# Block ends run chunk by chunk, x operands made tile by tile, an earlier first product and a spread Sinkhorn, in an attention and two-MoE kernel

### What is the reference?

```python
# attention in blocks of 64 keys; q, k, v are (4, 8, 576, 64)
attn = softmax of q k^T / 8 inside each block of 64 rows; out = attn v
x = out as (2304, 512)
# first stage: 8 experts, every token goes through each
logits = x @ w_gate; P = np.exp(logits - logits.max())
for _ in range(8):
    P /= P.sum(1, keepdims=True) + 1e-09
    P /= P.sum(0, keepdims=True) + 1e-09
    P *= N / E
for e in range(E):                       # w1 (8, 512, 1024), w2 (8, 1024, 512)
    out += P[:, e:e + 1] * (np.maximum(x @ w1[e], 0.0) @ w2[e])
# second stage ("maxout"): w1, w2, w3 (512, 768), w_out (768, 512)
h = np.maximum(np.maximum(x @ w1, x @ w2), x @ w3)
return h @ w_out
```

### Which lines change?

At each end of the expert stage the downs of the last two units are cut by halves of the block ("chunks") and interleaved with the turns of finished rows; for this, the last expert step holds three downs of the unit before for the lower tiles. The weights of the next unit are split ahead of that. The x operands of a maxout stage (and of the first expert stage) are made per token tile: `first_tile` makes the operands of m1 and m2 in one piece per tile, `second_tile` the rest. For the sets at the start of blocks 1 and 2 the sums stand one step earlier, and each operand follows the last product that reads its old contents. In the attention stage the first product comes at tile 8 and the weights are loaded and split earlier. The items of a Sinkhorn step are spread further apart among the products and downs. Semaphore counts are taken from the order. The core of it:

```diff
-        def expert_step(u, n):
-
-            d = [("d", n, t) for t in TILES] if n is not None else [None] * TPB
+        def first_step():
+
+            u, n = 0, 0
+            return [("m", u, 1), ("w1a", u + 1), ("m", u, 2), ("m", u, 5), ("c", u, "11"), ("w1s", u + 1), ("lo", u, "11"),
+                    ("m", u, 6), ("m", u, 3), ("c", u, "12"), ("w2", n), ("lo", u, "12"), ("m", u, 7), ("c", u, "22"),
+                    ("load1", u + 3), ("lo", u, "22"), ("m", u, 4), ("c", u, "21"), ("lo", u, "21"), ("load2", n + 2)]
+
+        def expert_step(u, tiles):
+
+            d = [tile and ("d", *tile) for tile in tiles]
             prep1 = [("w1a", u + 1)], [("w1s", u + 1)]
             prep2 = [("w2", down_after(u))]
             steps = [("m", u, 1), *prep1[0], d[0], ("m", u, 5), d[1], ("m", u, 2), ("c", u, "11"), d[2], *prep1[1], ("lo", u, "11"),
@@ -191,46 +198,65 @@
 
         def maxout_step(u, n, parts, first, last):
 
+
             d = [("d", n, TILES[p]) for p in parts] if n is not None else []
             d = [[x] for x in d] + [[]] * 2
-            prep = [("w1a", u + 1)] if u < LAST_U else []
-            prep_s = [("w1s", u + 1)] if u < LAST_U else []
+            prep = [("w1a", u + 1)] if u < LAST_U and not first else []
+            prep_s = [("w1s", u + 1)] if u < LAST_U and not first else []
...
-            steps = ([("m", u, 1)] if first else []) + [*prep, ("m", u, 5), ("m", u, 2), ("c", u, "11"), *d[0], ("m", u, 6), ("lo", u, "11"), *prep_s,
-                     ("m", u, 3), ("c", u, "12"), *d[1], *prep2, ("m", u, 7), ("lo", u, "12"), ("c", u, "22")]
-            steps += [] if last else [("m", u + 1, 1)]
+            steps = [*prep, ("m", u, 5)] + ([] if first else [("m", u, 2)]) + \
+                [("c", u, "11"), *d[0], ("m", u, 6), ("lo", u, "11"), *prep_s,
+                 ("m", u, 3), ("c", u, "12"), *d[1], *prep2, ("m", u, 7), ("lo", u, "12"), ("c", u, "22")]
+            steps += [] if last or first else [("m", u + 1, 1)]
...
+        def makes_lo(i, name):
+            if name in ("22", "T3", "21"):
+                return "pool"
+            return "pool" if name == "A" and i == 0 else "dve"
+
+        def first_tile(i, j):
+
+            return [("xh", i, "A", j)]
+
+        def second_tile(i, j):
+
+            return [("xt", i, "T1", j), ("xt", i, "T2", j), ("xh", i, "T1", j), ("xh", i, "22", j), ("xt", i, "T3", j), ("xh", i, "T2", j),
+                    ("xt", i, "T4", j), ("xh", i, "T3", j), ("xh", i, "T4", j)]
...
-        for m in range(TPC + 1, 10):
+            def stage(name, n):
+                return [(name, n)] if (0 if name == "g" else TPC) <= n < NT and (name, n) not in order else []
+            made = {"v": [x for j in range(TPC) if m - 4 == j for x in first_tile(0, j)] +
+                    [x for j in range(TPC) if m - 4 == TPC + j for x in second_tile(0, j)]}
+            return (stage("q", m), stage("e", m - 2), stage("n", m - 2), stage("v", m - 4) + (made["v"] if stage("v", m - 4) else []),
+                    stage("g", m - 5), stage("k", m), stage("t", m - 3), stage("s", m - 1))
+
+        order += [x for j in range(TPC) for x in first_tile(0, j)]
+        for m in range(TPC + 1, 8):
             for part in turn(m):
                 order += part
-            if m == 8:
+            if m == 6:
                 order += [("w1a", 0), ("w1s", 0)]
-        parts = turn(10)
-        order += parts[0] + [("xt", 0), ("xh", 0, "11")] + parts[1] + [("xh", 0, "T1")] + parts[2] + parts[3] + [("xh", 0, "21")] + parts[4] \
-            + [("xh", 0, "T2")] + parts[5] + [("xh", 0, "22"), ("xh", 0, "T3")] + parts[6] + [("xh", 0, "T4")] + parts[7]
-
-        fill = [x for s in range(EARLY_STEPS) for x in expert_step(s, s - 1 if s else None)]
+        parts = turn(8)
+        order += [("v", 4)] + second_tile(0, 1) + [("t", 5)] + parts[0] + parts[1] + parts[2] + parts[4] + [("v", 5)] + parts[5] \
+            + second_tile(0, 2) + [("m", 0, 1)] + parts[7]
+
+        fill = [x for s in range(EARLY_STEPS) for x in (expert_step(s, [(s - 1, t) for t in TILES]) if s else first_step()[1:])]
         pe_units = sum(x[0] in "md" for x in fill)
-        slots = 5 * 11
+        turns = [part for m in range(9, NT + 5) for part in turn(m)]
+        slots = sum(bool(part) and part[0][0] in "qvkts" for part in turns) - 2
...
-                extra = {2: [("gmax", 0)], 4: [("gmax", 1)], 6: [("gmax", 2)], 8: [("gmax", 3)], 11: [("gmax", 4)]}
+                extra = {2: [("gmax", 0)], 5: [("gmax", 1)], 7: [("gmax", 2)], 9: [("gmax", 3)], 11: [("gmax", 4)]}
             else:
                 it = 2 * (s - EARLY_STEPS - 1)
-                extra = {0: [("rows", it)], 2: [("cols", it)], 5: [("colsd", it)], 6: [("rows", it + 1)], 8: [("cols", it + 1)],
-                         11: [("colsd", it + 1)]}
+                extra = {0: [("rows", it)], 5: [("cols", it)], 6: [("colsd", it), ("rows", it + 1)], 11: [("cols", it + 1)],
+                         12: [("colsd", it + 1)]}
...
-                step = expert_step(u, n)
+                before = [(n, t) for t in TILES] if u else []
+                if s == UPS_E - 1:
+                    before = [None, (n, 0), None, (n, 1), None, (n, 2)]
+                step = expert_step(u, before)
...
-            n = b * DOWNS + UPS_E - 1
-            for i, t in enumerate(TILES):
-                order += [("d", n, t)] + ([("turn", b, TILES[i - 1])] if i else [])
-            order += [("turn", b, TILES[-1]), ("xt", 2 * b + 1)] + [("xh", 2 * b + 1, name) for name in XH]
+
+            n, i, u = b * DOWNS + UPS_E - 1, 2 * b + 1, b * UPS + UPS_E
+            order += [("d", n - 1, 3), ("w1a", u + 1), ("d", n, 0), ("d", n, 1), ("w1s", u + 1), ("d", n, 2), ("turn", b, 0),
+                      ("d", n - 1, 4), ("turn", b, 1), *first_tile(i, 0), ("d", n, 3), ("turn", b, 2), *first_tile(i, 1),
+                      ("d", n - 1, 5), *first_tile(i, 2), ("d", n, 4), ("turn", b, 3), ("d", n, 5), *second_tile(i, 0), ("turn", b, 4),
+                      ("m", u, 1), ("turn", b, 5), *second_tile(i, 1), ("m", u, 2), ("m", u + 1, 1), *second_tile(i, 2)]
             for g in range(QUARTS2):
                 for j in range(3):
                     u = b * UPS + UPS_E + 3 * g + j
@@ -301,22 +331,39 @@
                     step = maxout_step(u, n, (2 * j, 2 * j + 1), (g, j) == (0, 0), not more)
                     if b < NB - 1 and (g, j) == (0, 1):
                         step += [("xload", 2 * b + 2)]
+                    if b < NB - 1 and (g, j) == (QUARTS2 - 1, 1):
+                        at = [i for i, x in enumerate(step) if x[0] == "c"]
+                        for name, c in zip(("T4", "T3", "T2", "T1"), reversed(at)):
+                            step[c + 1:c + 1] = [("xt", 2 * b + 2, name, None)]
                     if b < NB - 1 and not more:
-                        mixed = []
+                        mixed, free = [], []
                         for x in step:
                             mixed.append(x)
-                            if x == ("c", u, "11"):
-                                mixed += [("xt", 2 * b + 2)]
-                        step = mixed + [("xh", 2 * b + 2, name) for name in XH]
+                            if x[0] == "m":
+                                mixed += free
+                                free = [("xh", 2 * b + 2, name, None) for name in XH if XH_PRODUCT[name] == x[2]]
+                                if x[2] == 5:
+                                    free = [("xh", 2 * b + 2, "11", None)] + free
+                        step = mixed + free
...
+        def x_source(i, name, part):
+            if name == "A":
+                return xr[:, :, columns(part)]
+            return t_block(i, name, part) if name[0] == "T" else x_block(int(name[0]), int(name[1]), part)
+
+        def x_operand(hl, name, part):
+            if name == "A":
+                return xc[:, 0:2, :, hl, columns(part)].rearrange("p a k n -> p (a k) n")
+            return xc[:, XH_PLACE[name], :, hl, columns(part)]
+
+        def x_products(name):
+            return (1, 2) if name == "A" else (XH_PRODUCT[name],)
...
+                    if m == 4:
+                        load_w1(0)
                     load_v(m)
                     if m == 5:
-                        load_w1(0)
-                    elif m == 7:
+                        load_w2(0)
+                    elif m == 6:
                         load_w1(1)
                     elif m == 8:
-                        load_w2(0)
+                        load_w1(2)
...
-            def sum_x(i):
-                b11, b12, b21, b22 = x_block(1, 1), x_block(1, 2), x_block(2, 1), x_block(2, 2)
-                t1, t2, t3, t4 = (t_sum[(i + 1) // 2 % 2][:, j] for j in range(4))
-                if i == 0:
-                    dve.wait_ge(x_copied, FIRST_TILES)
-                elif i % 2:
-                    dve.wait_ge(xr_copied, (i // 2 + 1) * TPB)
-                else:
```

(125 more changed lines are left out.)

51 lines of the change are left out of this document (21 added, 30 removed).

### What did one profiled run look like?

How to read it: one execution, slowest core, us unless ns; L and a number is a source line. 1 busy time by engine, 2 the same in 40 slices (tenths; PEclk the granted TensorE clock), 3 DMA queues, 4 the chain that set the end, 5 groups by cost and what they waited for, 6 DMA issues and landing times.

```text
span 2002.9 us, 28542 instructions
## 1 busy us (share of the span) xinstructions
PE 1911.0 (95%) x10603; PEld 1708.7 (85%) x10603; DVE 1059.3 (53%) x1689; ACT 805.2 (40%) x1425; POOL 1244.9 (62%) x1045
## 2 busy tenths in 40 slices
PE   8799899999998889999999999898999999999898
PEld 7688788888887788888888888787888888888687
DVE  3554676555555455555555555536555555555644
ACT  5543233343334434433333333444334343343442
POOL 2534456665654987665656656698666656666495
PEclk9999999999999999999999999898999999999999
DMA  9541112222221213221222212222222222222121
GB/s 201 133 122 54 53 53 74 65 73 64 64 73 54 84 58 100 68 70 63 64 74 65 73 64 64 65 83 85 65 73 73 65 64 65 73 71 66 42 64 42
DMA packets 159639, 146.54 MB, mean 73 GB/s; under 512 B 60944, under 2 KB 130064, under 8 KB 159248
## 3 DMA queue, kind: packets, MB, share of 16 engines
q1 hardware_dynamic: 159504, 144.74, 24.9%
HBM read 136.86 MB, written 7.86 MB: 72 GB/s over the span
## 4 chain that ended last, share of the span: by engine, by line
PE 87%; DVE 5%; POOL 4%; issue 2%; ACT 1%; DMA 0%; DVEq 0%; POOLq 0%; ACTq 0%
PE banks L1024 15%; PE banks L1023 14%; PE banks L1022 14%; PE banks L1001 14%; PE banks L1002 14%; PE banks L1003 13%; POOL w1c L530 1%; PE banks L921 1%; DVE h_sb L795 1%; DVE xc L751 1%; PE banks L941 1%; POOL xc L541 1%; DVE prob L854 1%; DVE acc L821 0%; POOL w1c L522 0%
## 5 line engine op out<-in xcount | busy, mean ns | idle before, releaser
L829 DVE SCALAR_TENSOR_TENSOR acc<-banks,prob,acc 128x512 f32<-128x512 f32 x516 | 387.4, 751 | 530.6 <-PE banks L1024 530.4
L1001 PE MATMUL banks<-xc,w1c 128*128 128x384 f32 x1722 | 588.6, 342 | 56.3 <-DVE xc L751 32.9
L1002 PE MATMUL banks<-xc,w1c 128*128 128x384 f32 x1722 | 584.9, 340 | 0.0
L1003 PE MATMUL banks<-xc,w1c 128*128 128x384 f32 x1722 | 581.8, 338 | 0.0
L530 POOL TENSOR_TENSOR w1c<-w_sum,w1c 128x1024 fp32r<-128x1024 f32 x123 | 295.6, 2404 | 349.1 <-ACT w1c L601 349.1
L1024 PE MATMUL banks<-w2c,h_sb 128*128 128x512 f32 x1260 | 501.7, 398 | 0.0
L1023 PE MATMUL banks<-w2c,h_sb 128*128 128x512 f32 x1260 | 499.4, 396 | 0.0
L1022 PE MATMUL banks<-w2c,h_sb 128*128 128x512 f32 x1260 | 496.1, 394 | 3.5 <-DVE h_sb L795 1.6
L647 ACT ACTIVATE h_sb<-banks 128x384 fp32r<-128x384 f32 x384 | 189.1, 492 | 722.5 <-DVE banks L765 245.1
L1001 PEld LDWEIGHTS banks<-xc,w1c 128*128 128x128 f32 x1722 | 327.5, 190 | 101.3 <-issue 42.9
L535 POOL TENSOR_TENSOR w2c<-raw,w2c 128x1024 fp32r<-128x1024 f32 x105 | 252.5, 2405 | 246.2 <-ACT w2c L607 246.2
(11 more groups left out here) (91 smaller groups left out, 1575.7 us busy)
## 6 DMA issues: line engine op xcount, KB each, us to landing
raw<-in_moe_w SPq DMA_DIRECT2D x219, 512.0 KB, 3.6
raw<-in_moe_w_out SPq DMA_DIRECT2D x9, 512.0 KB, 3.8
out<-acc SPq DMA_DIRECT2D x18, 256.0 KB, 2.0
rows_q<-in_q SPq DMA_DIRECT2D x16, 256.0 KB, 5.3
rows_k<-in_k SPq DMA_DIRECT2D x16, 256.0 KB, 5.4
rows_v<-in_v SPq DMA_DIRECT2D x16, 256.0 KB, 5.0
x_dram<-x_ring SPq DMA_DIRECT2D x12, 256.0 KB, 3.5
xr<-x_dram SPq DMA_DIRECT2D x2, 1536.0 KB, 7.0
```

Of the source, the lines that this page charges most:

```text
L829: ins = nc.vector.scalar_tensor_tensor(row, y, prob[:, m, e:e + 1], row, ALU.mult, ALU.add)
L1001: nc.tensor.matmul(dst, w_hi, xc[:, at, kt, HI, :], start=opens and kt == 0, stop=False, skip_group_check=True)
L1002: nc.tensor.matmul(dst, w_hi, xc[:, at, kt, LO, :], start=False, stop=False, skip_group_check=True)
L1003: last = nc.tensor.matmul(dst, w_lo, xc[:, at, kt, HI, :], start=False, stop=kt == 1, skip_group_check=True)
```

### How fast was the old version?

| | before |
|---|---|
| median of 3 runs | 2003.66 us (2003.52 to 2005.07) |
| profiled execution, its own time | 2005.11 us |
| span of its trace | 2002.9 us |
| PE busy | 1911.0 us (95%) |
| GpSimd (POOL) busy | 1244.9 us (62%) |
| DVE busy | 1059.3 us (53%) |
| ScalarE (ACT) busy | 805.2 us (40%) |
| mean DMA rate | 73 GB/s |

### Faster or slower?

About level: a run takes 0.25% less time than it did.

| | before | after |
|---|---|---|
| median of 15 runs | 2005.48 us (2001.60 to 2007.73) | 2000.37 us (1998.64 to 2003.86) |
| ratio to before | 1 | 0.9975, 95% interval 0.9968 to 0.9983 |
| profiled execution: its time, span | 2005.11 us, 2002.9 us | 2000.42 us, 1998.3 us |

What follows compares the result with a forecast made beforehand. TensorE was taken as the bound; block ends 27, block starts 14, Sinkhorn 7 and attention 3 us sum to 51 us, rounded down to 47 us since operand waits total only 32.9 us. Predicted 1957 us, range 1944 to 1974.

Steps and rivals of the forecast that it cites:

- What bounds it: Whole kernel: TensorE bounds it, and the change acts where TensorE stands idle or runs at the lower clock because it stood idle.
- Expert ends, 27 us forecast: Ends of the three blocks before maxout: downs, turns and products fill TensorE's gap; 9 us saved per end, 27 us for three.
- some 12 us: Block end: TensorE's gap from its last down at about 1889.3 us to the first product at 1901.93 us goes.
- 4 us of waiting per end: Block ends: waiting left over after the change, since DVE's work there stays, with GpSimd busier beside it.
- The clock behind a gap, 1 us per end forecast: Block ends: 1 us more saved per end, for the lower granted clock behind the gap of some 12 us.
- Block starts, 14 us forecast: Between blocks: earlier sums and operands following each product bring back 6 us idle and 1 us of clock, 14 us for two.
- 6 us idle: Block starts: idle time of TensorE expected back at each start, where it was busy 13.01 of 20 us.
- Sinkhorn, 7 us forecast: Sinkhorn: the column product, which waited 8.8 us for DVE, stands five TensorE units behind the rows instead of two; 7 us off.
- Attention, 3 us gain forecast: Attention stage: products from tile 8 on fill part of TensorE's gaps, earlier weight loads meet full DMA; 3 us net off.
- The forecast's way to a slower kernel: Sums and low parts at 2.49 us beside GpSimd hold block ends 11 us, earlier weight loads delay attention; about 2010 us, slower 0.02.

### Why was the prediction wrong?

The change was forecast to save 47 us and saved 5 us (ratio 0.9975, interval 0.9968 to 0.9983). The main cause lies at the three expert ends, which gave 5.2 us of the 27 us forecast: there the making of x operands on DVE, ScalarE and GpSimd sets the time, and TensorE has too little other work to cover it. With that work cut to a quarter of the columns the kernel took 1979.62 us, 21 us less than the changed kernel. The second cause is order. The change puts operand work that is not yet needed ahead of work that TensorE waits for, in queues that each engine takes in order. At the block starts, with the operands behind the last up unit again, the kernel took 1993.65 us, 7 us less. The attention stage became slower with its new order of compute and loads: with that stage put back whole the kernel took 1988.86 us, 12 us less.

**What bounds it: right.** TensorE is busy 95% of the span before and idle almost only in the stretches named (86.6 of its 91.9 us of idle time). Stretches without a change in order have the same length (282.00 and 281.99 us for units 13 to 31).

**Expert ends, 27 us forecast: 5.2 us measured.** Two terms of the sum failed. The first is the gap of "some 12 us". The forecast took product 5, at 1901.93 us, for the first product; product 1 had started at 1899.43 us, after a wait of 8.6 us. In the whole stretch TensorE was idle 12.2 us, but 2.5 us of that are two later waits for split weights, which stayed, and 1.1 us are small ones. The second is "4 us of waiting per end": it was 7.0 us. The products were moved as described, and product 1 started 1.1 us ahead of the last turn instead of 9.3 us behind it. But the wait moved to product 5, and TensorE's idle time per end fell only from 12.2 to 10.4 us. The forecast had named DVE's work as what stays, and did not add it up against TensorE's. Per tile there are four sums and three low parts on DVE; the first tile's set runs from 1886.38 to 1890.71 us, 4.3 us, and TensorE had only about 3 us of products to put beside the sets of all three tiles. Two of the seven operations run at double length. In the timeline of the changed kernel:

```profile
1892.28 0.42 DVE L816 TENSOR_TENSOR t_sum<-xr 128x256 f32<-128x256 f32 x1
1892.29 0.99 POOL L612 TENSOR_TENSOR xc<-xr,xc 128x256 fp32r<-128x256 f32 x1 [2.77 <-ACT xc L692]
1892.62 0.95 DVE L821 TENSOR_TENSOR xc<-t_sum,xc 128x256 fp32r<-128x256 f32 x1
```

The subtraction of 0.42 us takes 0.95 us when it meets GpSimd's 0.99 us, and ends about 0.3 us after that one has ended: it looks held rather than slowed. The Trainium skill, page "SBUF — State Buffer", section "SBUF: two separate sides", says that a DVE operation with both inputs in SBUF and a GpSimd operation that reads SBUF lock each other out for a whole instruction. The trace agrees: 0.42 us alone, 0.95 us beside it.

That the amount of operand work holds the ends was shown by leaving work out: with a quarter of the columns, on all three engines, the wait of product 5 was 1.9 us and each end 6 to 8 us shorter. Another order of the same work did not help. With T1, the operand of product 5, made first for all tiles, product 5 of block 0 waited 1.4 us instead of 7.0 us, but waits of 2.4 and 3.2 us came up behind it, and TensorE's idle time stayed (10.49 against 10.31 us). At the other two ends it grew by about 1 us. What part is DVE's work and what part the hand-overs between DVE and ScalarE stays open.

**The clock behind a gap, 1 us per end forecast: a term that went the wrong way.** At the end of block 2 the granted clock was at half for 10.24 us in both kernels. Of these, 5.5 us fell on idle time before the change and 4.4 us after it, so the work done at half clock rose from 4.77 to 5.80 us though the gap had become shorter. Over the three ends it rose from 13.2 to 15.5 us, a loss of about 1 us where 3 us of gain were forecast. In the kernel with T1 made first, whose one gap is broken into three, it was 12.86 us at the end of block 0, against 4.38 us in the changed kernel. That is 4 us of lost time with nearly the same idle time. That kernel took 2007.39 us, 7 us more than the changed kernel and 2 us more than the kernel before.

**Block starts, 14 us forecast: nothing, or 0.8 us lost.** The step that failed is "6 us idle" got back, by which all of the idle time was to go with the wait for the operands. There were two waits, in the timeline of TensorE before the change:

```profile
747.35 0.69 PE L1001 MATMUL banks<-xc,w1c 128*128 128x384 f32 x1 [3.81 <-DVE banks L775]
...
752.82 0.66 PE L1001 MATMUL banks<-xc,w1c 128*128 128x384 f32 x1 [3.19 <-DVE xc L751]
```

Product 4 of the last up unit waited 3.81 us for its corner sum, and the first product of the new block 3.19 us for its operand. The changed kernel has no wait at the second place and a longer one at the first, and the idle time of the start fell only from 6.99 to 6.14 us. In its timeline:

```profile
742.58 0.83 ACT L692 ACTIVATE xc<-t_sum 128x768 fp32r<-128x768 f32 x1
...
743.45 1.20 DVE L821 TENSOR_TENSOR xc<-t_sum,xc 128x768 fp32r<-128x768 f32 x1 [2.38 <-ACT xc L692]
...
746.42 0.57 DVE L845 TENSOR_TENSOR banks<-banks,m_sb 128x384 f32<-128x384 f32 x1 [0.24 <-DVE m_sb L878]
...
747.04 0.69 PE L1070 MATMUL banks<-xc,w1c 128*128 128x384 f32 x1 [5.08 <-DVE banks L845]
```

DVE stands idle for 2.38 us at a low part whose high part ScalarE has not made yet, while corner sums that TensorE needs stand behind it. With only the operands moved back and the sums left one unit earlier, the longest wait for a corner was 1.0 us and each start 3.2 us shorter than in the changed kernel, 1.7 us of it idle time. Against the kernel before, its two starts are 3.3 and 2.4 us shorter. So the earlier sums were a gain of the expected kind, and the interleaved operands took it back.

**Sinkhorn, 7 us forecast: the right step, with too small a size.** With only the items of the Sinkhorn steps put back at their old places the kernel took 2009.60 us, 9 us more, and the stretch from the fifth to the thirteenth up unit was 148.51 us long instead of 137.72 us. TensorE's idle time there was 12.98 us with the old places and 6.73 us in the changed kernel, close to the 7 us. What the forecast left out is the work at half clock behind the waits, 10.24 us against 3.41 us.

**Attention, 3 us gain forecast: 10.6 us lost in the stretch, 12 us in the kernel's time.** The sign was wrong. The forecast saw TensorE's idle time and took more work for it as the cure, with the loads as the only danger. The order of loads alone cost nothing that was measured (1999.97 us with it put back). With the order of compute alone put back the kernel took 1992.71 us, 7 us less than the changed kernel, and with both 1988.86 us. In the timeline of ScalarE in the changed kernel, and of TensorE:

```profile
41.16 0.42 ACT L692 ACTIVATE xc<-t_sum 128x256 fp32r<-128x256 f32 x1 [2.23 <-DVE t_sum L816]
...
44.22 0.42 ACT L692 ACTIVATE xc<-t_sum 128x256 fp32r<-128x256 f32 x1 [0.25 <-DVE t_sum L816]
44.54 0.58 ACT L644 ACTIVATE k_t<-banks 128x512 f32<-128x512 f32 x1
45.02 0.59 ACT L652 ACTIVATE probs_t<-banks 128x512 f32<-128x512 f32 x1
```

```profile
45.71 0.60 PE L1026 MATMUL banks<-probs_t,rows_v 64*64 64x64 f32 x12 [5.36 <-issue]
```

The profile names no releaser for this wait of 5.36 us, but TensorE goes on 0.1 us after the probabilities are evicted (45.61 us), and that eviction stands behind five operand copies for which ScalarE waits on DVE. So one tile's operands, by this reading of the timeline, cost TensorE 5.36 us; from 40 to 60 us the granted clock was 0.69. Up to the fifth up unit the changed kernel was idle 27.85 us and worked 28.51 us at half clock, with the attention stage put back 21.19 and 14.33 us. The difference of 6.7 us and half of 14.2 us make 13.8 us, and this stretch is 12.5 us longer. What part is due to the groups of operands and what part to the earlier first product was not separated; no run had one without the other.

**The forecast's way to a slower kernel** had DVE held by GpSimd at every operation. It was half seen. The double length shows on two operations of seven, and the longest gap at an end went from 8.6 us to only 7.0 us. The other half was earlier weight loads that delay the attention rows; putting the loads back recovered nothing by itself, and 4 us once the order of compute was put back too (1988.86 against 1992.71 us). The forecast gave a slower kernel a chance of 0.02 and ended its range at 1974 us, which left no room for ends that stay nearly as long as before.

### What carries over to other kernels?

Before a gap is priced, find the instruction that ends it: here the end of a chain of waits was product 5, and product 1 had started 2.5 us earlier. A wait that is taken away at one product is a gain only if the next operand that the engine needs comes in time too: sum up the work of the helping engines over the whole stretch and set it beside the work that is to cover it. Before work is put earlier into an in-order queue, look at what then stands behind it; a helper that waits in front of a pending eviction stops TensorE, as five small copies did for 5.36 us here. And where a change has parts in different stages, cut both traces at the same piece of work, since 10.8 us won and 10.6 us lost looked like nothing in the total.

### What did the runs show of the hardware?

At one expert end three short gaps cost more than one long gap, with nearly equal idle time: 10.31 us idle with 4.38 us of work at half clock, against 10.49 us idle with 12.86 us, which made the stretch 4.6 us longer. The granted clock of 0.75 in the 20 us behind the short gaps, against 1.00 behind the long one, is where this is seen. At the other two ends the idle time was not equal, and the work at half clock was higher by 3.4 and 2.6 us. A DVE subtraction of 128 x 256 with both inputs in SBUF took 0.42 us alone and 0.95 us beside a GpSimd subtraction of the same size.
